# A routed second layer with its second products in slice order, three entry buffers and weights fetched in four parts

## What was changed

The entries of a tile get a third buffer: `ent` for the gather, `ent3` for fetching `prev`, `ent2` for the scale and the scatter. VectorE puts out the place of tile 0 (`tile_0`) before the rest of the plan, and the sync engine loads tile 0's entries from it. The next expert's weights are asked for in four parts, between the slices of the first products of an expert's first tile, each part with its own semaphore. In the second products the loop over the eight slices of the hidden dimension (`f`) is outside and the loop over the three groups of entries (`s`) inside, so that three accumulations stand side by side in banks 4, 5 and 7; the third waits for the split of the transposed rows that lie in bank 7. In the early part the transposes of tile 0 stand after `f == 2` of the last slice instead of `f == 5`. VectorE's and GpSimd's order of rows is unchanged.

```diff
+RESULT = (4, 5, 7)
+        tile_0 = sb("tile_0", [P, 2, 1], I32)
+        ent3 = sb("ent3", [P, TS, 4], I32, where=turn2)
...
# sync engine
-            sp.wait_ge(plan_ok, 1)
+            sp.wait_ge(tile0_ok, 1)
+            where = place(0, tile_0)
             sp.wait_ge(x_stored, 16 * NBLK)
             sp.wait_ge(listed, 16 * 2 * BS * (NBLK + 1))
+            sp.wait_ge(xg_in, 32 * EARLY)
+            load_entries(where, ent, entG_in)
+            load_entries(where, ent3, entP_in)
+            sp.wait_ge(plan_ok, 1)
             ng = sp.value_load(plan[0:1, 1, NE:NE + 1], min_val=NE, max_val=GMAX)
...
             with sp.Fori(0, ng) as m:
                 sp.wait_ge(scattered, LEAD + m + 1)
-                load_entries(m, ent2, entS_in)
+                load_entries(place(m, tile_at), ent2, entS_in)
                 sp.wait_ge(xg_in, 32 * EARLY + 48 * (m + 2))
-                load_entries(m + 2, ent, entG_in)
+                load_entries(place(m + 2, tile_at), ent, entG_in)
+                sp.wait_ge(prev_in, 48 * (m + 1))
+                load_entries(place(m + 1, tile_at), ent3, entP_in)
# GpSimd, tile(m)
-                pool.wait_ge(entS_in, 32 * (m + 1))
+                pool.wait_ge(entP_in, 32 * (m + 1))
...
-                    pool.indirect_dma_start(prev[:, s, :], None, out, bass.IndirectOffsetOnAxis(ent2[:, s, 2:3], 0),
+                    pool.indirect_dma_start(prev[:, s, :], None, out, bass.IndirectOffsetOnAxis(ent3[:, s, 2:3], 0),
...
                 gather_rows(m + 2)
+                pool.wait_ge(entS_in, 32 * (m + 1))
# VectorE, make_plan: six small operations for tile_0 ahead of the rest
+                own(dve.tensor_copy(tile_0[:, 0, :], first[:, 0:1]))
...
+                dve.sem_inc(tile0_ok, 1)
# VectorE, tile: rows (the splits between them stay)
-                    dve.scalar_tensor_tensor(yrow[:, s, :], ps[4 + s % 2][:, 0:DM], ...
+                    dve.scalar_tensor_tensor(yrow[:, s, :], ps[RESULT[s]][:, 0:DM], ...
# ScalarE
             def tile(m, e, par, split_next):
                 g = m + EARLY
                 for f in range(F2T):
                     high_rows(g, f)
+                    if split_next and f % 2 == 0:
+                        load_part(e + 1, f // 2)
                 turn_rows(g + 1)
                 if split_next:
-                    act.wait_ge(ew_in, 16 * NPE * (e + 1))
-                    split_high(1 - par, 0, NPE, ew_raw, 0)
+                    for q in range(NPE):
+                        act.wait_ge(ew_in[q], 16 * (e + 1))
+                        split_high(1 - par, q, 1, ew_raw, 0)
...
-                if load_next:
-                    act.wait_ge(ewl_ok, NPE * (e + 2))
-                    load_expert(e + 2)
...
-            act.wait_ge(xg_in, 32 * EARLY + 48)
-            load_expert(1)
# TensorE
             def turn_rows(m, rows):
                 pe.wait_ge(xg_in, 32 * EARLY + 48 * (m + 1))
                 pe.wait_ge(xgl_ok, KD * (m + EARLY))
+                pe.wait_ge(row_ok, rows)
...
-                        if g == EARLY - 1 and s == ETS - 1 and f == 5:
-                            turn_rows(0)
+                        if g == EARLY - 1 and s == ETS - 1 and f == 2:
+                            turn_rows(0, LEAD)
...
-                turn_rows(m + 1)
-                pe.wait_ge(row_ok, rows)
-                for s in range(halves):
-                    if s == 2:
-                        pe.wait_ge(row_ok, rows + 1)
-                    for f in range(F2T):
-                        if s == 0:
-                            pe.wait_ge(gl_ok, low + f + 1)
-                        mm = second_product(par, s, f)
-                    mm.then_inc(o_mm, TS - halves + 1 if s == halves - 1 else 1)
+                turn_rows(m + 1, rows)
+                for f in range(F2T):
+                    pe.wait_ge(gl_ok, low + f + 1)
+                    for s in range(halves):
+                        if f == 0 and s == 2:
+                            pe.wait_ge(xgl_ok, KD * (m + EARLY + 1) + 2)
                         mm = second_product(par, s, f)
+                        if f == F2T - 1:
+                            mm.then_inc(o_mm, TS - halves + 1 if s == halves - 1 else 1)
```

More of the change, by code:

```diff
@@ L240, in build @@
         listed = sem("listed")
-        plan_steps, plan_ok = sem("plan_steps"), sem("plan_ok")
+        plan_steps, plan_ok, tile0_ok = sem("plan_steps"), sem("plan_ok"), sem("tile0_ok")
         early_in, shift_ok = sem("early_in"), sem("shift_ok")
         e0_in = [sem(f"e0_in{i}") for i in range(2)]
-        ew_in = sem("ew_in")
+        ew_in = [sem(f"ew_in{q}") for q in range(NPE)]
         ewh_ok, ewl_ok = sem("ewh_ok"), sem("ewl_ok")
-        entG_in, entS_in = sem("entG_in"), sem("entS_in")
+        entG_in, entS_in, entP_in = sem("entG_in"), sem("entS_in"), sem("entP_in")
         xg_in = sem("xg_in")
@@ L371, in _, with place, load_entries @@
                 sp.dma_start(e0_raw[q % 2][:, :], src[0, :, at:at + PIECE]).then_inc(e0_in[q % 2], 16)
-            def load_entries(m, to, signal):
-                first = sp.value_load(tile_at[0:1, 0, bass.ds(m, 1)], min_val=0, max_val=NE * NTOK - ET)
-                third = sp.value_load(tile_at[0:1, 1, bass.ds(m, 1)], min_val=0, max_val=NE * NTOK)
+            def place(m, table):
+                return (sp.value_load(table[0:1, 0, bass.ds(m, 1)], min_val=0, max_val=NE * NTOK - ET),
+                        sp.value_load(table[0:1, 1, bass.ds(m, 1)], min_val=0, max_val=NE * NTOK))
+            def load_entries(where, to, signal):
+                first, third = where
                 sp.dma_start(to[:, 0:ETS, :], all_lists[bass.ds(first, ET), :].rearrange("(s p) w -> p s w", p=P)).then_inc(signal, 16)
                 sp.dma_start(to[:, ETS:TS, :], all_lists[bass.ds(third, P), :].rearrange("(s p) w -> p s w", p=P)).then_inc(signal, 16)
-            sp.wait_ge(plan_ok, 1)
+            sp.wait_ge(tile0_ok, 1)
+            where = place(0, tile_0)
             sp.wait_ge(x_stored, 16 * NBLK)
             sp.wait_ge(listed, 16 * 2 * BS * (NBLK + 1))
+            sp.wait_ge(xg_in, 32 * EARLY)
+            load_entries(where, ent, entG_in)
+            load_entries(where, ent3, entP_in)
+            sp.wait_ge(plan_ok, 1)
             ng = sp.value_load(plan[0:1, 1, NE:NE + 1], min_val=NE, max_val=GMAX)
-            for m in range(2):
-                sp.wait_ge(xg_in, 32 * EARLY + 48 * m)
-                load_entries(m, ent, entG_in)
+            sp.wait_ge(xg_in, 32 * EARLY + 48)
+            load_entries(place(1, tile_at), ent, entG_in)
             with sp.Fori(0, ng) as m:
                 sp.wait_ge(scattered, LEAD + m + 1)
-                load_entries(m, ent2, entS_in)
+                load_entries(place(m, tile_at), ent2, entS_in)
                 sp.wait_ge(xg_in, 32 * EARLY + 48 * (m + 2))
-                load_entries(m + 2, ent, entG_in)
+                load_entries(place(m + 2, tile_at), ent, entG_in)
+                sp.wait_ge(prev_in, 48 * (m + 1))
+                load_entries(place(m + 1, tile_at), ent3, entP_in)
             sp.wait_ge(xg_in, 32 * EARLY + 48 * (ng + 2))
+            sp.sem_inc(passed, 1)
+            sp.wait_ge(entP_in, 32 * (ng + 1))
             sp.sem_inc(passed, 1)
@@ L966, in make_plan @@
                 own.settle()
+                blank_at, step = plan[:, 1, 1:2], plan[:, 1, 2:3]
+                own(dve.tensor_scalar(step, full[:, 0:1], 1, None, ALU.min))
+                own(dve.tensor_scalar(blank_at, first[:, 0:1], ET - NE * NTOK, None, ALU.add))
+                own.settle()
+                own(dve.tensor_tensor(step, step, blank_at, ALU.mult))
+                own(dve.tensor_copy(tile_0[:, 0, :], first[:, 0:1]))
+                own.settle()
+                own(dve.tensor_scalar(tile_0[:, 1, :], step, NE * NTOK, None, ALU.add))
+                own.settle()
+                dve.sem_inc(tile0_ok, 1)
                 own(dve.scalar_tensor_tensor(packed, full, 4, packed, ALU.mult, ALU.add))
@@ L1053, in tile @@
                     dve.wait_ge(o_mm, ETS * EARLY + TS * m + s + 1)
-                    dve.scalar_tensor_tensor(yrow[:, s, :], ps[4 + s % 2][:, 0:DM], ent2[:, s, 3:4].bitcast(F32), prev[:, s, :],
+                    dve.scalar_tensor_tensor(yrow[:, s, :], ps[RESULT[s]][:, 0:DM], ent2[:, s, 3:4].bitcast(F32), prev[:, s, :],
                                              ALU.mult, ALU.add).then_inc(row_ok, 1)
@@ L1240, in high_rows, with load_part @@
                 act.activation(gh[:, f, :], ps[f % 4][:, 0:T], ACT.Relu).then_inc(gh_ok, 1)
-            def load_expert(e):
-                for q in range(NPE):
+            def load_part(e, q):
                     src, at = (ew1, q * PIECE) if q * PIECE < W1P else (ew2, q * PIECE - W1P)
                     act.dma_start(ew_raw[:, q * PIECE:(q + 1) * PIECE],
-                                  src[bass.ds(e, 1), :, at:at + PIECE].rearrange("a p n -> (a p) n")).then_inc(ew_in, 16)
```

(21 more changed lines are left out.)

## The computation

```python
def reference(r, k, v, w, u, moe..., moe2...):
    y = linear_attention(r, k, v, w, u)          # 4 batches, 8 heads, 768 steps, 48 channels
    x = y.transpose(0, 2, 1, 3).reshape(3072, 384)
    # first layer: three products to 768 columns, their maximum, one product back to 384
    x = np.maximum(np.maximum(x @ w1, x @ w2), x @ w3) @ w_out
    # second layer: 8 experts, each token goes to its best two
    noisy = x @ w_gate + np.log1p(np.exp(x @ w_noise)) * noise
    top2 = np.argpartition(-noisy, 2, axis=1)[:, :2]
    top2_w = softmax(noisy[top2])
    for e in range(8):
        for k in range(2):
            mask = top2[:, k] == e
            h = np.maximum(x[mask] @ ew1[e], 0.0)              # 384 -> 1024
            out[mask] += top2_w[mask, k, None] * (h @ ew2[e])  # 1024 -> 384
    return out
```

## The kernel as it stood

| what | value |
|---|---|
| median of 3 runs | 916.11 us (910.5 to 917.78) |
| profiled execution, its own time / its span | 915.11 us / 913.3 us |
| TensorE (PE) busy | 872.1 us, 95% |
| VectorE / ScalarE / GpSimd busy | 459.0 us (50%) / 264.2 us (29%) / 406.4 us (44%) |
| first products of the second layer, 384 wide (matmuls of the first of three passes) | 312, or 13 tiles of 24 |
| the same, 256 wide, after the early tiles | 96, or 4 tiles of 24 |
| VectorE, one row block `yrow` | 616 ns |
| granted TensorE clock, 636 to 640 us / 830 to 880 us | 0.57 / 1.00 of full speed |

### Its profile

One profiled execution on the slowest core, in us unless ns is written; L12 is line 12 of the kernel. 1 busy time (PEld: TensorE's weight loads), 2 busy tenths in 40 slices (PEclk: granted clock), 3 DMA queues, 4 the chain that ended last, 5 costly groups with the idle time before them and its releaser, 6 DMA issues.

```text
span 913.3 us, 19296 instructions
## 1 busy us (share of the span) xinstructions
PE 872.1 (95%) x6544; PEld 852.3 (93%) x6545; DVE 459.0 (50%) x1057; ACT 264.2 (29%) x500; POOL 406.4 (44%) x404
## 2 busy tenths in 40 slices
PE   3799999999999999999998999998999999999996
PEld 2689999999999999999998899998999999999996
DVE  7554364846466464845572564352533525264322
ACT  1251232313232233215312343241424214143210
POOL 5443443526354353525533654444343434444533
PEclk9799999999999999999999999999999999999999
DMA  7676222222122221023205431525143251522222
GB/s 180 146 230 205 62 52 63 45 67 60 45 61 63 65 56 42 2 74 99 56 19 198 146 108 47 179 60 194 47 152 107 55 193 57 208 74 59 61 61 73
DMA packets 96283, 86.06 MB, mean 94 GB/s; under 512 B 53146, under 2 KB 85602, under 8 KB 96208
## 3 DMA queue, kind: packets, MB, share of 16 engines
q1 hardware_dynamic: 76560, 32.03, 14.1%
q0 software_dynamic: 12416, 26.28, 9.3%
q10 hardware_dynamic: 7232, 26.74, 7.9%
HBM read 70.35 MB, written 21.35 MB: 100 GB/s over the span
## 4 chain that ended last, share of the span: by engine, by line
PE 48%; DMA 2%; DVE 2%; issue 2%; POOL 0%; SPq 0%; POOLq 0%; ACT 0%; DVEq 0%
PE ps L1358 15%; PE ps L1360 15%; PE ps L1359 15%; PE ps L1407 2%; DMA xg<-x_rows,ent 1%; DMA ent<-lists 1%; DMA e_raw<-ew 0%; POOL xg L557 0%; DVE w1l L902 0%; PE ps L1397 0%; DVE yrow L1039 0%; DVE plan L969 0%; DVE tile_f L1007 0%; POOLq L92 0%; DVE gl L1027 0%
## 5 line engine op out<-in xcount | busy, mean ns | idle before, releaser
L1358 PE MATMUL ps<-yh,wh 128*128 128x384 f32 x432 | 148.6, 344 | 6.1 <-ACT hmax L1141 3.5
L1358 PE MATMUL ps<-xgh,w1h 128*128 128x384 f32 (+1 forms) x456 | 145.8, 320 | 3.0 <-issue 2.6
L1360 PE MATMUL ps<-xgh,w1l 128*128 128x384 f32 (+1 forms) x456 | 145.7, 320 | 0.0
L1359 PE MATMUL ps<-xgl,w1h 128*128 128x384 f32 (+1 forms) x456 | 145.6, 319 | 0.0
L1360 PE MATMUL ps<-yh,wl 128*128 128x384 f32 x432 | 145.1, 336 | 0.0
L1359 PE MATMUL ps<-yl,wh 128*128 128x384 f32 x432 | 145.0, 336 | 0.0
L1240 ACT ACTIVATE gh<-ps 128x384 fp32r<-128x384 f32 x136 | 66.8, 492 | 268.9 <-PE ps L1360 268.9
L1033 DVE SCALAR_TENSOR_TENSOR gl<-ps,gh 128x384 fp32r<-128x384 f32 x136 | 75.7, 558 | 130.3 <-ACT gh L1240 129.5
L1358 PE MATMUL ps<-w2h,gh 128*128 128x384 f32 x408 | 138.7, 340 | 0.5 <-DVE gl L1027 0.5
L1359 PE MATMUL ps<-w2l,gh 128*128 128x384 f32 x408 | 136.7, 335 | 0.0
L1360 PE MATMUL ps<-w2h,gl 128*128 128x384 f32 x408 | 136.7, 335 | 0.0
(11 more groups left out here) (199 smaller groups left out, 1547.7 us busy)
## 6 DMA issues: line engine op xcount, KB each, us to landing
ew_raw<-ew ACTq DMA_DIRECT2D x28, 768.0 KB
v_sb<-vN SPq DMA_DIRECT2D x24, 192.0 KB, 2.9
wraw<-moe_w SPq DMA_DIRECT2D x8, 576.0 KB, 6.1
out<-zrow SPq DMA_DIRECT2D x1, 4608.0 KB, 17.3
x_rows<-x_sb ACTq DMA_DIRECT2D x8, 576.0 KB, 3.6
kn_sb<-kN SPq DMA_DIRECT2D x20, 192.0 KB, 3.1
k_raw<-kT SPq DMA_DIRECT2D x48, 72.0 KB, 1.9
r_raw<-rT SPq DMA_DIRECT2D x48, 72.0 KB, 2.0
```

What stands on the lines that cost most here:

```text
L1358: pe.matmul(o, ah, bh, start=start, stop=False)
L1359: pe.matmul(o, ah, bl, start=False, stop=False)
L1360: return pe.matmul(o, al, bh, start=False, stop=stop)
```

## Timing with the edit

New time over old: 1.0142, so slower.

The changed kernel took 926.55 us (median of 10 runs, 923.95 to 930.48), the kernel before 913.76 us on the same chip (median of 10). The ratio is 1.0142, with a 95% interval of 1.0117 to 1.0166: slower by 1.4%, inside the predicted range near its upper end, and far from the likeliest case.

The account below looks back on a forecast made before the run. The prediction took TensorE to bound the second layer; costs of +14.2 us less gains of 8.5 made some +6 us, put a little lower for stalls that may hide: 919 us, range 908 to 929.

Parts of the forecast that it names:

- bank 7: Second layer, 13 three-slice tiles: third slice waits for the split of the transposes, about 0.6 us each, +8 us.
- the likeliest case: Whole kernel: time within 1% of the kernel before, chance 0.65.
- slower by over 1%: Whole kernel: the changed kernel takes over 1% longer than the kernel before, chance 0.25.
- expert 1's weights: End of expert 0's single tile: two splits and two rows delay expert 1, +3.7 us, perhaps +1.5 us at half clock.
- the end: Very end of the kernel: the three scatters bunch up, +1 us.
- the gap at an expert's boundary: Expert's boundary: without the weight burst, 2.6 us of issue and about 2 us of slow clock go, -4.5 us.
- the waits for gathered rows: First and second tiles: of 4.6 us of row waits about 3 go, with 1 us of slow clock, -4 us.
- part of the stalls may hide: Second layer's sum of some +6 us: some stalls may not show, so the likeliest case was put a little lower.
- strongest way to a time that is not slower: Second layer: the split reaches bank 7 in time and the gaps close, which gives 908 us.

## Afterwards

### Why the prediction missed: the right stalls, the main one sized too small

The prediction was 919 us, with the time within 1% of the kernel before as the likeliest case (0.65) and slower by over 1% at 0.25. It named the order by slices as the source of the costs, and that is so; its sum was too small.

**The main cause** of the 1.4% is the order by slices of the second products (slices of the hidden dimension outside, the three groups of entries of a tile inside). With this order alone taken back the kernel took 907.83 us, where the whole change took 926.55 and the kernel before 915.12 (913.76 in the runs beside the change). It costs at four places, all from the same fact, that three groups of a tile now start and end together:

- *Bank 7, 11.4 us.* The third group's first product comes about 1 us after the transposes, into a bank that VectorE is still reading for the split of the transposed rows. Each of the 13 tiles of three groups grew from 25.96 to 26.84 us. With the third group one slice behind in the same banks a tile took 25.97 us and the kernel 914.27.
- *Expert 1's weights, 5.2 us.* All rows end with the tile, and VectorE kept two splits of weights of 1.75 us between them. Expert 0 has one tile after the early ones, so TensorE waited 3.8 us and then ran at half clock (granted clock 0.50, 1.2 GHz, for 3.1 us; a product 0.32 us instead of 0.17). With all splits ahead of the rows the wait was gone and the kernel took 920.0 us.
- *Half tiles, 0.9 us,* from the same splits: in two tiles whose successor has only 256 entries, TensorE's short first products caught up with the late VectorE. With all splits ahead of the rows these tiles came 0.5 us earlier each.
- *The end, 1.7 us:* three rows and three scatters bunch up behind the last products instead of one. With the third group a slice behind and all splits ahead of the rows 1.1 us of it was left.

**Against it stand 7.3 us of gain** from the three entry buffers, the early place of tile 0 and the weights in parts: that is the difference of the run without the order by slices to the kernel before. No run separates these parts; in the traces the gain is 5.5 us, and 4.4 of them lie in the one tile where TensorE had rested 2.6 us at an expert's boundary (30.38 us before, 25.97 with the order taken back).

**Point by point.**

- The prediction named bank 7 as the largest cost. Right; but it put 0.6 us on each tile, 8 us in all, and 0.88 us and 11.4 us were measured. This is the step that failed. It let TensorE come to bank 7 at 594.6 us, the end of the transposes, which the profile models, plus six products of 0.17 us, and the split leave the bank at 595.16. The split was timed well: in the changed kernel it ended 2.57 us after the start of the transposes, where the prediction had 2.55. TensorE comes earlier, because the first product starts before that modelled end. In the timeline of the kernel before six products start from 593.35 us on, and the next is due at 594.48:

```profile
593.35 0.43 PE L1358 MATMUL ps<-w2h,gh 128*128 128x384 f32 x1
...
594.31 0.33 PE L1360 MATMUL ps<-w2h,gl 128*128 128x384 f32 x1
594.48 0.33 PE L1358 MATMUL ps<-w2h,gh 128*128 128x384 f32 x1
```

  That is 0.12 us more. In the changed kernel the waiting product starts 0.05 us after the split, and the second one comes 0.10 us late (0.27 us behind the first, where 0.17 is usual). With the 0.56 us of the prediction's own working, 595.16 less 594.6, that is 0.83 us. The profile's idle column is too small for a like reason: it counts from the end of the last matmul, 0.34 us after its start, where the next start was due after 0.17. The Trainium skill bears on this in "TensorE: Matmul & The Clock Gate", section "Single matmul latency": at full clock, a lone bf16 matmul of 128 rows and 128 columns of weights takes (398 + N) / 2.4 ns for N output columns. For 384 columns this gives an estimate of 326 ns. The trace agrees for the fp32r products here, with 0.33 to 0.34 us for one, though the profile models these ends; from start to start it shows 0.17 us.
- It put 3.7 us and about 1.5 us of half clock on expert 1's weights. Right: 3.8 us of listed wait, 5.2 us with what follows.
- It put 1 us on the end, for three scatters that bunch up. Measured 1.7.
- It didn't see the half tiles, 0.9 us. VectorE's delay was in the sum only where an expert has a single tile.
- It put 4.5 us of gain on the gap at an expert's boundary (2.6 us of issue and the slow clock after it). Right: that tile gained 4.0 us net of bank 7, and none of the five traces with the weights in parts has more than 0.3 us of issue there. That the burst of weights itself made the gap is argued from the DMA share (0.96 to 1.02 in the 5 us before it); no run put back the burst alone.
- It put 4 us of gain on the waits for gathered rows. In the profiled execution tile 0's transposes started 3.1 us earlier. This size isn't settled: in the four experiments, which share this part, the same transposes started at 500.73 to 505.33 us (504.51 before). The clock has a part in it: after a wait for rows of 1.8 us at about 485 us the granted clock from 487 to 490 us was 1.00 in the changed kernel, and 0.62 after a wait just as long in the one with the third group a slice behind.
- Its costs and gains gave +6 us, and it then went down to +3 because "part of the stalls may hide". No row spoke for that. With the four costs at their measured size, 11.4 + 5.2 + 0.9 + 1.7, and the gains of 4.0 and 3.1 the sum is 12.1 us, which is the difference of the spans. So of the 9.2 us between the forecast +2.9 and these 12.1, bank 7 is 3.4 and the step down without a row 2.8; the gains that came out smaller are 1.4, the half tiles 0.9 and the end 0.7.
- Its strongest way to a time that is not slower, the split out of bank 7 in time and the gaps closed, stood at 908 us. By its own terms the other costs, 6.2 us, remain then, which makes 914. With the third group one slice behind, where bank 7 no longer stops TensorE, the kernel took 914.27 us.

### What to carry to other kernels

Where TensorE is full, read the price of a wait in the middle of its stream from the starts: the distance between two starts, less the usual one, and what the next start is late. Here that was more than the idle time in the row (0.56 us listed, 0.84 lost by the starts, 0.88 by the tile); the idle time of the weight loads, 0.89 us, came close. Before groups of products are interleaved, ask of every bank who still reads it at the moment of the first product, and which engine now gets all results at once with other work queued between them. A lag of one slice and another order on VectorE brought the interleaved form from 926.55 to 908.49 us, yet not below the plain order (907.83 us). The medians don't tell these two apart; in the traces, counted from tile 0's transposes, the plain order takes 1.1 us less.

### What the runs showed that was not expected

Three accumulations in three banks, changed every three matmuls, run at the same pace as one after the other: 25.97 us for a full tile in both orders, 0.17 us from start to start. And one pause was followed by half clock: after 3.8 us of idle time at tile 0's end (4.2 us from start to start) the granted clock was 0.50 for 3.1 us, while it was 1.00 over the 6 us from each of the 13 transposes that a pause of 0.9 us follows.
